# The order in which GpSimd asks for q in a linear attention kernel: pairs 2 and 3 ahead of the weights, later pairs at the head of a weight piece

### Which function is being tuned?

```python
for t in range(S):
    state = alpha[:, :, t, :, None] * state + np.einsum('bhd,bhe->bhde', k[:, :, t], v[:, :, t])
    y[:, :, t] = np.einsum('bhd,bhde->bhe', q[:, :, t], state)
```

### What was edited?

`load_q(2)` moves ahead of the wait for v of pair 0, so it stands ahead of the coefficients' and all weights' DMAs. `load_q(3)` moves between the requests for the first two weight pieces and piece 0's work. The loads of later pairs go from the tail of piece j to its head: the same pair at the same piece by the same formula, now ahead of the wait for the piece's data. The loop behind the pieces, which would have issued loads still due, goes; it had none to issue.

```diff
@@ -317,6 +317,7 @@
         nc.gpsimd.affine_select(out=causal[:], in_=causal[:], compare_op=ALU.is_ge, fill=0.0, base=0,
                                 pattern=[[1, P]], channel_multiplier=-1).then_inc(setup, 1)
+        load_q(2)
         pool.wait_ge(v_loaded[0], 16)
         prepare_weights(pool, rec_done, NPAIR, load_q)
@@ -924,8 +925,13 @@
             for j in range(2):
                 nc.gpsimd.dma_start(stage(j), pieces[j][0]).then_inc(w_loaded[j], 16)
-            next_q = 2
+            load_q(3)
+            next_q = 4
             for j, (src, hi, lo, g) in enumerate(pieces):
+                pairs_before = ends[min(j + 1, len(ends) - 1)] * (pairs - 1) // ends[-1]
+                while next_q < min(pairs_before + 2, pairs):
+                    load_q(next_q)
+                    next_q += 1
                 pool.wait_ge(w_loaded[j % 2], 16 * (j // 2 + 1))
                 if g is not None:
@@ -939,15 +945,9 @@
                 if j + 2 < len(pieces):
                     pool.wait_ge(w_lo, j + 1)
-                    pairs_before = ends[j + 1] * (pairs - 1) // ends[-1]
-                    while next_q < min(pairs_before + 2, pairs):
-                        load_q(next_q)
-                        next_q += 1
                     if pairs_before > 0:
                         pool.wait_ge(pairs_done, pairs_before)
                     nc.gpsimd.dma_start(stage(j + 2), pieces[j + 2][0]).then_inc(w_loaded[j % 2], 16)
-            for n in range(next_q, pairs):
-                load_q(n)
```

### What does the profiler show before the change?

How to read it: one execution, slowest core, us unless ns; L and a number is a source line. 1 busy time by engine, 2 the same in 40 slices (tenths; PEclk the granted TensorE clock), 3 DMA queues, 4 the chain that set the end, 5 groups by cost and what they waited for, 6 DMA issues and landing times.

```text
span 808.1 us, 16313 instructions
## 1 busy us (share of the span) xinstructions
PE 778.5 (96%) x5406; PEld 725.5 (90%) x5406; DVE 687.9 (85%) x1251; ACT 593.0 (73%) x1214; POOL 303.4 (38%) x405
## 2 busy tenths in 40 slices
PE   7799999899989999999999999999999999999998
PEld 6577777688889999999999999999999999999988
DVE  6599999799989888898889888988889888988854
ACT  6377787688867876787678867786778677877743
POOL 2998889223223332333223322332323232323211
PEclk9799999999999999999999999999999999999999
DMA  7799999310100010001000100010001000000000
GB/s 169 176 237 253 239 243 255 99 31 1 30 1 1 11 41 2 9 11 39 10 0 10 39 10 0 10 39 10 0 10 39 10 0 10 11 11 1 10 21 30
DMA packets 93542, 42.96 MB, mean 53 GB/s; under 512 B 80632, under 2 KB 90432, under 8 KB 93504
## 3 DMA queue, kind: packets, MB, share of 16 engines
q1 hardware_dynamic: 88944, 28.92, 14.6%
q0 software_dynamic: 4560, 13.57, 5.8%
HBM read 33.04 MB, written 9.44 MB: 53 GB/s over the span
## 4 chain that ended last, share of the span: by engine, by line
PE 67%; DVE 15%; ACT 9%; issue 4%; DMA 2%; POOL 1%; SPq 1%; ACTq 0%; DVEq 0%; POOLq 0%
PE h_ps L1172 18%; PE acc_ps L1198 17%; PE y_ps L1154 12%; PE z_ps L1216 12%; PE chunks_ring L336 2%; DVE work L1416 2%; PE z_ps L1226 2%; DVE rec L1408 2%; DVE den L1404 2%; DVE chunks_kp L623 2%; DVE chunks_err L616 2%; DVE chunks_rec L619 2%; ACT rec L1305 1%; ACT g_hi L1295 1%; PE chunks_turn_k L392 1%
## 5 line engine op out<-in xcount | busy, mean ns | idle before, releaser
L1355 POOL TENSOR_TENSOR g_lo<-work,g_hi 128x384 fp32r<-128x384 f32 x128 | 130.5, 1020 | 403.2 <-ACT g_hi L1295 403.2
L1172 PE MATMUL h_ps<-x,w 128*128 (+1 forms) x1143 | 224.8, 340 | 5.9 <-DVE work L1426 4.3
L1198 PE MATMUL acc_ps<-g_hi,w 128*128 128x384 f32 x768 | 219.3, 340 | 2.2 <-POOL g_lo L1355 2.2
L1172 PEld LDWEIGHTS h_ps<-x,w 128*128 128x128 f32 x1143 | 200.5, 188 | 12.2 <-DVE work L1426 8.4
L1198 PEld LDWEIGHTS acc_ps<-g_hi,w 128*128 128x128 f32 x768 | 141.9, 189 | 2.8 <-POOL g_lo L1355 2.8
L1267 ACT ACTIVATE h<-h_ps 128x384 f32<-128x384 f32 x128 | 61.6, 481 | 100.0 <-PE h_ps L1172 99.9
L1198 PE MATMUL acc_ps<-g_lo,w 128*128 128x384 f32 x384 | 130.2, 339 | 0.0
L1421 DVE SCALAR_TENSOR_TENSOR den<-h,ncoef,den 128x384 f32<-128x384 f32 x128 | 78.6, 614 | 40.1 <-ACT den L1270 38.9
L1216 PE MATMUL z_ps<-w,x 128*128 128x512 f32 x396 | 100.2, 397 | 2.3 <-DVE lnT L1438 2.3
L1154 PE MATMUL y_ps<-w,lnT 128*128 128x384 f32 x528 | 99.9, 338 | 0.0
L1295 ACT ACTIVATE g_hi<-work 128x384 fp32r<-128x384 f32 x128 | 68.1, 532 | 39.0 <-DVE work L1416 33.8
(11 more groups left out here) (162 smaller groups left out, 1127.4 us busy)
## 6 DMA issues: line engine op xcount, KB each, us to landing
chunks_kin<-in_k_dram SPq DMA_DIRECT2D x32, 144.0 KB, 3.3
chunks_vin<-in_v_dram SPq DMA_DIRECT2D x16, 288.0 KB, 4.4
wstage<-in_moe_w_in_dram POOLq DMA_DIRECT2D x9, 512.0 KB, 5.0
attention_out<-solu SPq DMA_DIRECT2D x64, 72.0 KB, 2.6
out_dram<-ysb SPq DMA_DIRECT2D x24, 192.0 KB, 1.8
work<-in_alpha_dram SPq DMA_DIRECT2D x30, 144.0 KB, 3.5
chunks_qin<-in_q_dram POOLq DMA_DIRECT2D x28, 144.0 KB, 3.7
x<-attention_out SPq DMA_DIRECT2D x7, 576.0 KB, 3.9
```

The source lines that it names most:

```text
L1172: mm = nc.tensor.matmul(h_ps[:, s % 2, 0:TT], w1[:, wz, kc, s * P:(s + 1) * P], xs[:, xz, kc, :], start=(n == 0), stop=(n == 3 * KC - 1))
L1198: mm = nc.tensor.matmul(acc_ps[:, dc, 0:TT], w2[:, wz, f, dc * P:(dc + 1) * P], rhs, start=(f == 0 and n == 0), stop=(f == FC1 - 1 and n = ...
L1355: nc.gpsimd.tensor_tensor(g_lo[:, 1 - o, :], gate[:, 1 - o, :], g_hi[:, 1 - o, :].bitcast(F32), ALU.subtract).then_inc(glo_done, 1)
```

### How fast was the old version?

| | us |
|---|---|
| median of the three runs | 809.77 |
| the profiled execution, its own time | 809.93 |
| its span | 808.1 |
| attention stage, until the first layer's loop begins | about 158.8 |
| TensorE busy | 778.5 (96% of the span) |
| VectorE busy | 687.9 (85%) |
| ScalarE busy | 593.0 (73%) |
| GpSimd busy | 303.4 (38%) |

### Did it help?

The edit saved 0.5% of the run time.

The changed kernel takes 805.74 us (median of 15 runs, 803.13 to 809.14), where the kernel before takes 809.77 (15 runs, 807.56 to 813.46): a ratio of 0.995, 95% interval 0.9933 to 0.9968, so 2.6 to 5.4 us faster. The profiled execution took 806.36 us, its span is 804.5.

The account below looks back on a forecast made before the run. Bound in the attention stage: body 2 lost 8.76 us to pair 2's late q and the halved clock. 8.76 less 2.46 for pair 4 gives 6.3 us off 809.93, so 803.5 us; range 801.3 to 806.8.

Parts of the forecast that it names:

- the forecast's own range: Whole kernel: d from 0 to 2.1 and half a microsecond for landings, 4.5 to 7.6 us off, 802.2 to 805.3.
- the case of the falling clock: Rival, body 4: clock falls while TensorE stands, costing 2.97 us; 3.3 us off, 806.5; chance 0.17.
- Body 2's 8.76 us go: Body 2: pair 2's early load removes the 5.79 us stand and 2.97 us of slow matmuls.
- Step 1: Pair 2's q load early, from about 9.6 us: 8.76 us off, with 288 KB put in front of weight piece 0.
- a delay d: Weight piece 0's delay behind pair 2's 288 KB: between nothing and 2.1 us, taken as 0.8; less than nothing excluded.
- Step 2: Pair 3's load between weight requests and piece 0: costs nothing; up to 1.2 us would show if piece 0's data came early.
- Step 3: Later q loads one piece's work earlier: only pair 4 late, in body 4, by 1.66 + d = 2.46 us.
- room, not time: Later q loads and weight requests swap order, putting requests 1.7 us earlier at 12 places; counted as no time change.
- The clock stays full in body 4: Body 4: a 2.5 us stand is shorter than the about 3 us TensorE kept full clock before; no clock cost.
- Pair 4 comes in time: Rival, body 4: piece 0 not delayed and q lands in 2.4 us, no wait; 8.0 us off, 801.8; chance 0.13.
- GpSimd stays the bound: Rival, several bodies: pairs 5 and 6 also late by 1 to 2 us; 4.5 us off, 805.3; chance 0.08.
- slower: Rival: piece 0 lands so late that the kernel slows, from d = 4.1 us on; 811.7 at d = 6; chance 0.02.

Follow-up runs that it names:

- pair3_by_rule: The changed kernel with `load_q(2)` early but no `load_q(3)`, pair 3's q left to the new rule (head of piece 2): 805.41 us, ratio 0.9942 to the kernel before.
- q_ahead_of_request: The changed kernel with each later q load in front of the request for the next weight piece: 806.32 us, ratio 0.996 to the kernel before.
- busy_wait: The changed kernel with 14 identity transposes on TensorE ahead of body 4's wait for q: 804.79 us, ratio 0.9942 to the kernel before.
- tails: The changed kernel with later q loads back at the tail of a piece, pairs 2 and 3 still early: 808.80 us, ratio 0.9991 to the kernel before.
- one_more_ahead: The changed kernel with its rule for later q loads looking one piece further ahead: 802.27 us, ratio 0.991 to the kernel before.
- again: The changed kernel once more with no edit, as a control: 804.52 us, ratio 0.9941 to the kernel before.
- busy_start: The changed kernel with TensorE's idle transposes ahead of the wait for g_ln, 8 in place of 6 behind it: 805.56 us, ratio 0.995 to the kernel before.
- pair4_ahead: The changed kernel with pair 4's q alone asked for two pieces earlier: 802.48 us, ratio 0.9907 to the kernel before.
- heads_alone: The changed kernel without the two early loads, pairs 2 and 3 also by the new rule: 806.61 us, ratio 0.9954 to the kernel before.
- both: The changed kernel with the edits of one_more_ahead and busy_start together: 800.78 us, ratio 0.99 to the kernel before.

### Why was the prediction right, and where it was not?

The direction, the mechanism and the place of the rest were right, and 805.74 lies in the range; the gain was 4.0 us by the medians where 6.3 were forecast. The point, 803.5, is missed by 2.2 us, and the forecast's own range ended at 805.3; the stated range held because it was drawn to take in the case of the falling clock, and that case came.

*Body 2's 8.76 us go.* Right: 8.85 us. Pair 2's load began at 9.99, not 9.6, and its two issues took 1.93 us, not 1.71; the coefficients' request moved by 0.04 us all the same.

*Step 1 costs piece 0 a delay d between nothing and 2.1 us.* Wrong, in sign. Piece 0's work began at 19.62, 0.5 us earlier than before. Its data were asked for at 12.99 and took 5.5 us, although 288 KB more stood ahead of them, where they took 6.88 before. I had excluded less than nothing with the argument that nothing it waits for comes earlier; but the landing of piece 0 alone differs by 1.4 us between the two orders of requests. The two idle windows that I gave as the lower bound leave out the one between them, 12 to 14 us, in which the share was 1.04. Why piece 0 landed sooner stays open; no kernel was made for it.

*Step 2 costs nothing.* Nearly. The case that I named as a condition came: with the data there at about 18.5 us, pair 3's issue held piece 0 until 19.62, some 1.1 us. So pair 3's issue is on the chain to pair 4's q. pair3_by_rule shows that leaving it out is no better, since pair 3 then comes late itself.

*Step 3, pair 4 is the one late pair, by 1.66 + d.* The place was right, and so was the size, 2.54 us against 2.46, but by two errors that cancel. The walk through GpSimd's pieces gave 37.12 for the issue without d; it was 36.59. The term that was mis-sized is the landing: 4.0 us taken from a load that stood ahead of its weight request, 5.5 measured behind one. The prediction did say that the order of loads and requests swaps, and counted it as "room, not time": the step that failed. q moved behind up to 512 KB in GpSimd's own queue, for 1.3 us each in the median (3.7 to 5.0); q_ahead_of_request, with the order turned back, has 3.9. The Trainium skill, "DMA: Bandwidth & Descriptors", section "Two DMAs through the same engine are not ordered", states that descriptors within one queue of one DMA engine start in order. That fits these landings; no run here shows single descriptors.

*The clock stays full in body 4* (the sum, with 0.17 for the other case). Wrong in both profiles of this kernel: the rival case happened, for 2.8 us in one and 1.0 us in the other by the comparison with busy_wait. I had argued from one row of before, where the clock held for about 3 us, that a stand of 2.5 us is too short. It fell after stands of 2.54 and 2.32 us, when the matmuls had begun again, so that row was no bound. In full size the rival gives 806.5, the profiled execution took 806.36. This is the largest of the missing microseconds: body 4 cost 5.1 us where 2.46 were forecast, and about 2.5 of that was the slow clock.

*Pair 4 comes in time, GpSimd stays the bound, slower.* None happened: pair 5's and 6's room held, and GpSimd's last piece ended at 142.55 us, within the forecast 142 to 145.

### What carries over to other kernels?

When a late load is repaired, walk the same queue on to the next load with the shortened loop, and let the rule that orders loads run ahead of the new pace; here the first half of such a repair kept nothing that the medians show (ratio 0.9991 for tails, 0.995 for the change, 0.991 with one piece more). Count what a moved DMA comes to stand behind in its own queue: here q landed 1.1 to 1.3 us later behind the weights, and passing it back to the front made the weights late in their turn. A wait of TensorE can have a second price in its clock, and that part differs between executions. An order that leaves no wait may so be the steadier one: one_more_ahead's 6 runs spread over 1.9 us, again's 6 over 3.8. But busy_wait's 6 spread over 4.5 us, although the clock held through body 4 in its profile, so this is not settled. And before the start of a kernel is made faster, follow the chain of the late load back: here it began in body 1, and an earlier body 1 was kept.

### What did the runs show of the hardware that was not expected?

The granted clock fell in body 4 around stands of 2.54 us in the changed kernel, 2.32 in again and 2.84 in busy_start, and stayed at half for 3.5 to 7 us. In the first two it was still full from 42 to 43 us, in which the stand ended, and fell after the matmuls had begun again.

The same stand does not always do it. One of 2.25 to 2.28 us at 216 to 228 us, in every profile, came with a fall in six of twelve and cost about 1.5 us there. In body 1 the clock fell in three profiles (pair4_ahead, tails, q_ahead_of_request), with stands of 1.52 to 1.73 us for g_ln before it, and stayed full in the changed kernel, heads_alone, one_more_ahead and pair3_by_rule after stands of 1.51, 1.51, 1.53 and 1.59 us. With transposes in the place of such a stand (busy_start, busy_wait, both) it stayed full there; for body 1 that shows little, as it stayed full in most profiles without them too.

A q load of 144 KB that GpSimd asked for took 3.0 us (before, the pair asked for at 120.43) to 6.6 us (heads_alone, pair 2) from issue to landing, as the median of a pair's two DMAs. It was slower with a weight request just ahead of it in GpSimd's queue.
